# The q and k projections of a linear attention from unsplit fp32, one matmul per head on half of the array's rows

### What does this kernel compute?

```python
def phi(x):                                    # x: (4, 8, 576, 64), w_phi: (64, 128)
    proj = np.einsum('bhsd,df->bhsf', x, w_phi)
    proj = proj - np.max(np.abs(proj), axis=-1, keepdims=True)
    return np.concatenate([np.exp(proj), np.exp(-proj)], axis=-1)
q_p, k_p = (phi(q), phi(k))
kv = np.einsum('bhsf,bhsd->bhfd', k_p, v)
z = np.sum(k_p, axis=2)
num = np.einsum('bhsf,bhfd->bhsd', q_p, kv)
den = np.einsum('bhsf,bhf->bhs', q_p, z)[..., None] + 1e-06
x = (num / den)                                # then (2304 tokens, 512)
h = (x @ w1) * (x @ w2) @ w3 @ w_out           # d_ff 1024
r = np.maximum(h @ w_in, 0.0)                  # d_ff 2048
out = (r * r) @ w_out2
```

### What was edited?

Split copies, casts, subtractions and their semaphores go. `project` reads the raw fp32 buffers. For each of the four chunks it makes two matmuls with 64 rows each, head 0 on rows 0 to 63, head 1 on rows 64 to 127, each with that head's 64 rows of `w_phi`. Head 0 writes slots 0 to 3, head 1 slots 4 to 7, which are two banks of PSUM. The tail stays one matmul with 128 rows. The readers of the slots are renumbered to match. PE waits for the loads of k and q, and SP's reloads wait for the projections. In the feed-forward stage DVE gets a wait for the last store of x ahead of its first split there.

```diff
-                for c in range(CHUNKS + 1):
-                    slots = slice(2 * c, min(2 * c + 2, SLOTS))
-                    blocks = slice(0, 2) if c < CHUNKS else slice(2, 3)
-                    for i, (a, b) in enumerate(TERMS):
-                        last = pe.matmul(ps_proj[:, slots, :], src[:, a, c * P:(c + 1) * P], phi[:, b, blocks, :],
-                                         start=(i == 0 and c % 2 == 0), stop=(i == 2), skip_group_check=True)
-                return last
+                for c in range(CHUNKS):
+                    for h in range(2):
+                        rows = slice(h * HEAD_DIM, (h + 1) * HEAD_DIM)
+                        pe.matmul(ps_proj[:, CHUNKS * h + c, :], src[rows, c * P:(c + 1) * P], phi_raw[rows, h, :],
+                                  start=(c == 0), stop=True, skip_group_check=True)
+                return pe.matmul(ps_proj[:, 2 * CHUNKS, :], src[:, FULL:WIDE], phi_raw[:, 2, :], start=True, stop=True)
...
-                pe.wait_ge(k_lo, n + 1)
+                pe.wait_ge(k_loaded[s], 16 * (turn + 1))
                 pe.wait_ge(zq_done, n)
-                project(ks).then_inc(kproj_done, 1)
+                project(k_raw[s]).then_inc(kproj_done, 1)
...
-                pe.wait_ge(q_lo, n + 1)
+                pe.wait_ge(q_loaded[s], 16 * (turn + 1))
                 pe.wait_ge(zk_done, n + 1)
-                project(qs).then_inc(qproj_done, 1)
+                project(q_raw[s]).then_inc(qproj_done, 1)
...
                 if reused:
-                    sp.wait_ge(k_lo, n - 1)
+                    sp.wait_ge(kproj_done, n - 1)
                 sp.dma_start(k_raw[s][:, :], kT[n]).then_inc(k_loaded[s], 16)
                 if reused:
-                    sp.wait_ge(q_lo, n - 1)
+                    sp.wait_ge(qproj_done, n - 1)
...
-            def qk_lo_part(n, s):
-
-                for raw_in, split, hi, lo in ((k_raw, ks, k_hi, k_lo), (q_raw, qs, q_hi, q_lo)):
-                    dve.wait_ge(hi, n + 1)
-                    dve.tensor_tensor(split[:, LO, :], raw_in[s][:, :], split[:, HI, :].bitcast(F32), ALU.subtract)\
-                       .then_inc(lo, 1)
...
-            def qk_hi_part(n, s, turn):
-
-                for raw_in, loaded, split, proj_done, hi in ((k_raw, k_loaded, ks, kproj_done, k_hi),
-                                                             (q_raw, q_loaded, qs, qproj_done, q_hi)):
-                    act.wait_ge(loaded[s], 16 * (turn + 1))
-                    act.wait_ge(proj_done, n)
-                    act.copy(split[:, HI, :], raw_in[s][:, :]).then_inc(hi, 1)
...
+            dve.wait_ge(x_stored, 16 * PAIRS)
             for i in range(X_EARLY, P4):
                 x_lo(dve, ff, 0, i)
```

More of the change, by code:

```diff
@@ L270, in attention @@
         v_loaded = [sem(f"v_loaded{s}") for s in range(2)]
[L271 to L276, removed]
         kproj_done = sem("kproj_done")
@@ L400, in kv_sign @@
                     for c in range(CHUNKS):
-                        pe.matmul(ps_kv_v[:, sign, h, :], ek[:, sign, 2 * c + h, :], vs[s][:, c, h, :],
+                        pe.matmul(ps_kv_v[:, sign, h, :], ek[:, sign, CHUNKS * h + c, :], vs[s][:, c, h, :],
                                   start=(c == 0 and h == 0 and sign == 0), stop=False, skip_group_check=True)
@@ L408, in transpose_features @@
                 for c in range((CHUNKS + 1, CHUNKS)[h]):
-                    last = pe.transpose(ps_t_flat[:, c * P:(c + 1) * P], zq[:, min(2 * c + h, 2 * CHUNKS), :],
-                                        ident[:, :])
+                    slot = CHUNKS * h + c if c < CHUNKS else 2 * CHUNKS
+                    last = pe.transpose(ps_t_flat[:, c * P:(c + 1) * P], zq[:, slot, :], ident[:, :])
                 return last
@@ L498, in w_product @@
                     last.then_inc(wp_done, 1)
-            pe.wait_ge(phi_lo, 1)
-            first_half(0, 0)
+            pe.wait_ge(phi_loaded, 16)
+            first_half(0, 0, 0)
             pe.wait_ge(ones_written, 6)
@@ L504, in _ @@
             second_half(0, 0, 0)
-            first_half(1, 1)
+            first_half(1, 1, 0)
             second_half(1, 1, 0)
-            first_half(2, 0)
+            first_half(2, 0, 1)
             second_half(2, 0, 1)
-            first_half(3, 1, (0, 0))
+            first_half(3, 1, 1, (0, 0))
             second_half(3, 1, 1, (0, 1))
             with pe.Fori(2, PAIRS // 2) as i:
-                first_half(2 * i, 0, (i - 2, 2))
+                first_half(2 * i, 0, i, (i - 2, 2))
                 second_half(2 * i, 0, i, (i - 2, 3))
-                first_half(2 * i + 1, 1, (i - 1, 0))
+                first_half(2 * i + 1, 1, i, (i - 1, 0))
                 second_half(2 * i + 1, 1, i, (i - 1, 1))
@@ L556, in divide, with pair @@
                                   ALU.mult).then_inc(x_done, 1)
-            def qk_lo_part(n, s):
-                for raw_in, split, hi, lo in ((k_raw, ks, k_hi, k_lo), (q_raw, qs, q_hi, q_lo)):
-                    dve.wait_ge(hi, n + 1)
-                    dve.tensor_tensor(split[:, LO, :], raw_in[s][:, :], split[:, HI, :].bitcast(F32), ALU.subtract)\
-                       .then_inc(lo, 1)
-            def pair(n, s, last=False, w=None):
+            def pair(n, w=None):
                 shifted(n, kproj_done, neg_max_k, mk_done, zk, zk_done, ek_done, 2 * n)
@@ L571, in pair @@
                     divide(n - 1, 1, numB_done, xB_done)
-                if not last:
-                    qk_lo_part(n + 1, 1 - s)
                 if w is not None:
@@ L582, in w_prod_lo @@
                    .then_inc(wp_lo, 1)
[L584 to L587, removed]
             dve.wait_ge(v_framed, 2)
@@ L598, in _ @@
             for n in range(3):
-                pair(n, n % 2)
+                pair(n)
                 for i in range(2 * n, min(2 * n + 2, WOUT_CHUNKS + 1)):
@@ L602, in _ @@
                     split_lo(dve, raw, i % 2, out, i)
-            pair(3, 1)
+            pair(3)
             w_lo(dve, ff, 0, 0)
             w_lo(dve, ff, 0, 1)
[L607 to L613, removed]
+            with dve.Fori(2, PAIRS // 2) as i:
+                pair(2 * i, i - 2)
+                pair(2 * i + 1)
             w_prod_lo(KF1 - 2)
@@ L660, in copy_kv, with pair @@
                 act.copy(kv[:, :, :, :], ps_kv_v).then_inc(kv_copied, 1)
-            def pair(n, s, turn, last=False, w=None, pieces=()):
+            def pair(n, w=None, pieces=()):
                 if previous(n):
@@ L665, in pair @@
                 exp_k(n)
-                if not last:
-                    qk_hi_part(n + 1, 1 - s, turn + s)
                 if previous(n):
@@ L682, in w_prod_hi @@
                 act.copy(wprod[HI][:, bass.ds(m * D_MODEL, D_MODEL)], ps_w[:, :]).then_inc(wp_hi, 1)
-            act.wait_ge(phi_loaded, 16)
-            act.copy(phi[:, HI, :, :], phi_raw[:, :, :]).then_inc(phi_hi, 1)
-            qk_hi_part(0, 0, 0)
             for n in range(3):
-                pair(n, n % 2, n // 2, pieces=range(2 * n, min(2 * n + 2, WOUT_CHUNKS + 1)))
-            pair(3, 1, 1)
+                pair(n, pieces=range(2 * n, min(2 * n + 2, WOUT_CHUNKS + 1)))
+            pair(3)
             w_hi(act, ff, 0, 0)
             w_hi(act, ff, 0, 1)
[L694 to L700, removed]
+            with act.Fori(2, PAIRS // 2) as i:
+                pair(2 * i, i - 2)
+                pair(2 * i + 1)
             w_prod_hi(KF1 - 2)
```

5 lines of the change are left out of this document (1 added, 4 removed).

### What does the profiler show before the change?

One profiled execution on the slowest core, in us unless ns is written; L12 is line 12 of the kernel. 1 busy time (PEld: TensorE's weight loads), 2 busy tenths in 40 slices (PEclk: granted clock), 3 DMA queues, 4 the chain that ended last, 5 costly groups with the idle time before them and its releaser, 6 DMA issues. The chain is left out here.

```text
span 951.6 us, 14885 instructions
## 1 busy us (share of the span) xinstructions
PE 927.2 (97%) x5568; PEld 860.2 (90%) x5568; DVE 613.9 (65%) x814; ACT 427.6 (45%) x692; POOL 220.9 (23%) x222
## 2 busy tenths in 40 slices
PE   6999999999979999999999999999999999999998
PEld 6999999999968999999999999998988899999897
DVE  5756555555537666656666678776776767766652
ACT  4554444535344344434444355444454444543433
POOL 0100000000126432533262324331241331213100
PEclk9999999999999999999999999999999999999999
DMA  5542142314213111411141124322124212123101
GB/s 158 165 131 77 57 126 89 116 54 130 101 62 119 45 45 46 177 45 45 45 177 45 45 67 155 124 76 84 50 111 155 66 68 73 62 72 128 67 23 67
DMA packets 52552, 84.39 MB, mean 89 GB/s; under 512 B 24592, under 2 KB 30992, under 8 KB 51728
## 3 DMA queue, kind: packets, MB, share of 16 engines
q1 hardware_dynamic: 52496, 83.64, 26.5%
HBM read 69.47 MB, written 14.16 MB: 88 GB/s over the span
## 5 line engine op out<-in xcount | busy, mean ns | idle before, releaser
L846 PE MATMUL banks<-xc,wc 128*128 128x384 f32 x2016 | 411.2, 340 | 9.7 <-PEq L220 5.0
L846 PEld LDWEIGHTS banks<-xc,wc 128*128 128x128 f32 x2016 | 359.9, 189 | 33.6 <-issue 8.5
L926 ACT COPY s<-banks 128x384 f32<-128x384 f32 x144 | 69.1, 480 | 235.1 <-PE banks L846 235.1
L1036 DVE TENSOR_TENSOR c<-s,banks 128x384 f32<-128x384 f32 x144 | 79.6, 553 | 95.5 <-PE banks L846 59.7
L132 POOL TENSOR_TENSOR w_raw<-w_raw 128x256 f32<-128x256 f32 x48 | 37.0, 771 | 439.2 <-DMA w_raw<-in_w_units 439.2
L163 DVE TENSOR_TENSOR wc<-w_raw,wc 128x1024 fp32r<-128x1024 f32 x96 | 118.5, 1243 | 28.8 <-ACT wc L157 28.7
L1045 DVE TENSOR_TENSOR pg<-c,pg 128x384 fp32r<-128x384 f32 x120 | 92.2, 774 | 45.4 <-ACT pg L933 44.5
L890 PE MATMUL banks<-wprod_hi,pg 128*128 128x512 f32 x432 | 113.1, 393 | 0.0
L890 PE MATMUL banks<-wprod_lo,pg 128*128 128x512 f32 x432 | 112.3, 393 | 0.0
L933 ACT CAST pg<-c 128x384 fp32r<-128x384 f32 x120 | 61.8, 515 | 95.1 <-DVE c L1091 55.5
L868 PE MATMUL banks<-pg,wprod_hi 128*128 128x256 f32 (+1 forms) x384 | 97.8, 338 | 0.2 <-DVE pg L1045 0.2
(11 more groups left out here) (75 smaller groups left out, 1102.3 us busy)
## 6 DMA issues: line engine op xcount, KB each, us to landing
w_raw<-in_w_units SPq DMA_DIRECT2D x48, 384.0 KB, 3.9
wo_raw<-in_w_out SPq DMA_DIRECT2D x24, 512.0 KB, 3.5
w_raw<-in_w_units SPq DMA_DIRECT2D x48, 128.0 KB, 3.9
k_raw<-in_kT SPq DMA_DIRECT2D x16, 320.0 KB, 3.8
q_raw<-in_qT SPq DMA_DIRECT2D x16, 320.0 KB, 4.2
x_raw_dram<-xt SPq DMA_DIRECT2D x16, 288.0 KB, 2.9
x_raw<-x_raw_dram SPq DMA_DIRECT2D x3, 1536.0 KB, 6.7
y_raw_dram<-stage SPq DMA_DIRECT2D x3, 1536.0 KB, 6.7
```

The source lines that it names most:

```text
L846: last = pe.matmul(bank, ff.wc[u % 2][:, w, i, k * P:(k + 1) * P], x[:, a, k, :], start=(i in (P1, P2, P5) and t == 0 and k == 0), stop=(t ...
L926: act.copy(out[:, :], y_bank).then_inc(copied, 1)
L1036: dve.tensor_tensor(out[:, :], {P2: s1, P5: s3, P3: s2}[i][:, :], z_bank, ALU.add).then_inc(done, 1)
```

### How fast was the old version?

| | |
|---|---|
| median of 3 runs | 955.1 us (953.58 to 958.74) |
| the profiled execution: its own time | 953.42 us |
| its span in the trace | 951.6 us |
| PE busy | 927.2 us, 97% of the span, 5568 records |
| DVE busy | 613.9 us, 65% |
| ACT busy | 427.6 us, 45% |
| POOL busy | 220.9 us, 23% |
| DMA | 84.39 MB, mean 89 GB/s |

### What happened to the run time?

Run time went down by 0.79%.

| | before | after |
|---|---|---|
| median | 953.58 us (11 runs, 952.93 to 959.21) | 948.13 us (11 runs, 942.81 to 952.68) |
| profiled execution: its own time, span | 953.42, 951.6 us | 947.44, 945.7 us |

The ratio is 0.9921, 95% interval 0.9894 to 0.9947: 5.4 us less in the medians, 6.0 in the two profiled executions, where 9.5 were forecast.

A forecast was written before the change was run, and what follows sets the result against it. TensorE (PE), near full in nearly every slice after the first, was taken as the bound. −5.6 (q), −0.6 (pairs 1 and 2) and −3.3 (start) sum to −9.5 us, from a median of 955.1 to 945.6 us; range 939 to 973.

The forecast's parts named there:

- Halves in parallel (1.12 us for nine matmuls): Projection: matmuls on disjoint row halves overlap fully, eight costing as four, so nine take 1.12 us before changes of shape.
- Rivals A: Projection: no overlap, weight loads go one at a time, 2.02 to 2.43 us per nine matmuls; 971 to 974 us; chance 0.33.
- B: Projection: half an overlap, three slots per chunk, 1.87 us per projection; 956 us, no tellable difference; chance 0.14.
- Change of shape (0.15): Projection: going to half rows and back for the tail costs 0.15 us each, 0.30 in all, making 1.42 us.
- Rival C: Projection: full overlap and a free switch of shape, 1.12 us per projection; 940.2 us; chance 0.06.
- q saves 0.37: Steady pairs: the q projection takes 1.42 us in place of 1.79, saving 0.37 in each of 15 pairs, 5.6 us.
- k saves at most 0.08: Steady pairs: transposes behind the k projection wait for ACT's exponential, so at most 0.08 us shows; 0 taken.
- Pairs 1 and 2, 0.6 more: Pairs 1 and 2: PE waits for DVE's shift of k; an earlier k projection end gives 0.3 us each at most.
- The start, −3.3: Pair 0: first matmul 2.0 us earlier, first k projection 0.9 shorter, first q projection 0.4 shorter; −3.3 us.
- Splits, moved waits of SP, the new wait in feed-forward: Dropped ACT casts and DVE subtractions, SP's reload waits, and DVE's wait for the last store of x: 0 us each.

The follow-up runs named there:

- the first experiment: Changed kernel with the projection's two loops exchanged, four matmuls of head 0, then four of head 1; 998.08 us, one run, against 959.3 for the kernel before.
- two added changes: Changed kernel with the projection's full-row tail matmul between the second and third chunk, so rows in use change four times, not two; 969.83 us, one run.
- the fifth experiment: Changed kernel with the quarter of the weight product moved ahead of the transposes behind the k projection; 948.55 us, ratio 0.9899 to the kernel before.
- the two kernels with a filled start: Kernel before and changed kernel, each with seven unread fp32 matmuls added behind its first k projection; 952.02 and 941.96 us.
- the filler: Changed kernel with seven unread fp32 matmuls in PE's wait behind the first k projection; 941.96 us, ratio 0.9823 to the kernel before.
- the wide tail alone: Changed kernel with the 64-column product's weights widened to 128 columns, the extra results unused; 945.25 us, ratio 0.9872 to the kernel before.

### Why was the prediction right or wrong, step by step?

**Halves in parallel (1.12 us for nine matmuls): right.** Eight slots of 0.112 for sixteen records, both heads' first ones together. Rivals A (2.02 to 2.43) and B (three slots for a chunk) are out, and the first experiment shows what the missing alternation would cost. The rule of the Trainium skill, TensorEngine Tiling (Array Packing), Key Properties, that tiles load and multiply in parallel is borne out by those rows, 16 records in eight slots.

**Change of shape (0.15): mis-sized.** It is 0.20 us, measured by two added changes. A projection is 1.51 us, not 1.42. The 0.15 came from sharing out a leftover around the 64-column product, and was carried over from a change of columns to one of rows. (Removing that product's own changes gives only 0.12 a pair, but that is no price of theirs: the wide records put there stand 0.112 us apart, the narrow ones 0.059.) The forecast had bounded one change at 0.165 at most, so the 0.20 lies beyond its bound too. That changing the tiling mode drains the engine, as the Trainium skill has it on the same page, same section, agrees with the trace, with 0.20 us for each change. Rival C is out.

**q saves 0.37: mis-sized.** It saves 0.26, and the step above accounts for 0.09 of the 0.11. **k saves at most 0.08: the mechanism right, the size off.** PE does wait for ACT, but 0.05 us from its end to the load, not 0.10, and the k part gains 0.14. That the exponential is the releaser is seen in pair 2, where it ends 1.55 us behind the k projection's start (37.00 and 35.45) in place of 1.41 (180.16 and 178.75), and the transposes come 1.60 behind it (37.05) in place of 1.46, later by the same 0.14; and in the fifth experiment, which takes the wait away and brings the k part to 1.51. Together a pair gives 0.41 where 0.37 stood: two errors of opposite sign.

**Pairs 1 and 2, 0.6 more: about right**, read from the two kernels with a filled start: the stretch from pair 1 to pair 2 is 0.71 us shorter and the next one 0.63, against 0.41 later, 0.5 us more in all.

**The start, −3.3: the step that failed.** The −2.0 for the first matmul came (−2.1), and its three terms together nearly did, 3.03 us at the first k-v product. But the step took the pace of PE behind it as given. Its records run at half pace for some 9 us from the first k-v product on; 3.9 us went back, and pair 1 starts 0.9 late. That this pace is the cause, and that it comes of the wait ahead of it, is shown by the filler, which gives the 5.2 to 5.7 us back and changes nothing else on PE's way. Why the changed stream stays at the lower level longer than the one before, with the same wait of 3.00 us, is not isolated: PE is busy for 2.80 of the first 10 us where it was for 3.43, but the kind of records differs too. The place to look had been there: the forecast took the clock as 0.9 or more throughout from the page's slices, while a narrower window of the same trace reads 0.76 from 10 to 16 us.

**Splits, moved waits of SP, the new wait in feed-forward: nothing, right.** DVE and ACT are freed by what was forecast, to no effect. The store of x is issued at 272.20; DVE's first instruction at 278.68 is still held by ACT:

```profile
278.68 0.96 DVE L214 TENSOR_TENSOR xc<-x_sum,xc 128x768 fp32r<-128x768 f32 x1 [4.44 <-ACT xc L208]
```

**The sum.** As run, the −6.0 us between the two profiled executions are +0.1 up to pair 3, where −4.6 was forecast; −5.0 in the twelve pairs from there to pair 15; −0.6 from there to feed-forward; and −0.5 inside it, priced at nothing. So the start failed by 4.7 us, and 0.04 more in each pair and the end gave 1.2 back. With the start free of its penalty −9.5 would have met −10.1, in part by luck: the two errors in a pair nearly cancel, and the −3.3 of the start stand against −2.8 at pair 1 of the filled kernels. There is luck in the forecast's 945.6 as well: it started from 955.1, the median of 3 runs, and 11 runs give 953.58, which hides 1.5 of the 4 us by which the gain fell short.

### What carries over to other kernels?

Matmuls on disjoint row halves cost one slot for two if neighbours in the order alternate the halves; count the changes of shape against that, 0.20 us each, and group them. When a step ahead of a long PE stream gets shorter, ask what PE does in the time freed: where it stands, check the pace of the records behind it, by their spacing and count and not by the clock column alone. A few unread matmuls in such a gap were worth more here than half of the whole change.

### What did the runs show of the hardware that was not expected?

- PE takes matmuls of the other row half out of their turn: with eight of one half queued first, 16 records took 13 slots.
- A busy PE does not by itself mean full pace. With the halves not alternated, PE was at half rate until 87.6 us, with the tail in the middle until 48.9, alternated with the tail last until 22.6, each without a gap from 12 us on. What of the half-row stream decides this is open; no run here separates it from the order of the rest.
- Waits of 1.76 and 1.71 us were followed by stretches of 10 to 14 us at a granted clock of 0.50; waits of 1.43 and 1.47 us at the same place, 1.48 with the filler and 1.55 with the wide tail alone, were not. But with the halves not alternated a wait of only 1.03 us was followed by 10 us at 0.50. So the length of the wait alone does not decide; what does is open.
- A trace's clock records begin only where the clock first becomes full (22.59 us in the changed kernel, 48.88 with the tail in the middle, 87.57 with the halves not alternated, 9.76 in the kernel before), and the column counts the time ahead of that as 1.00. There the spacing of the records tells the pace, 0.213 us against 0.112, and the column doesn't.
- The fillers narrow the spread too: 942.81 to 952.68 us without them in 11 runs, 941.7 to 942.77 in 4 with the seven at the start. Two of those 11, 942.81 and 943.94, come close to the filled kernel; neither has a trace.
